# Attention scores for 64 queries at a time instead of 128

**Profile.** One profiled execution on the slowest core, in us unless ns is written; L12 is line 12 of the kernel. 1 busy time (PEld: TensorE's weight loads), 2 busy tenths in 40 slices (PEclk: granted clock), 3 DMA queues, 4 the chain that ended last, 5 costly groups with the idle time before them and its releaser, 6 DMA issues. The chain is left out here.

```text
span 1413.0 us, 21354 instructions
## 1 busy us (share of the span) xinstructions
PE 1394.3 (99%) x7261; PEld 1146.8 (81%) x7261; DVE 813.8 (58%) x1498; ACT 687.2 (49%) x1016; POOL 702.1 (50%) x613
## 2 busy tenths in 40 slices
PE   8999999999999999999999999999999999999997
PEld 7887888888888888888888888888888788887886
DVE  7655788777768867777677486770002900065660
ACT  5333443443443533434434312545666666666664
POOL 5552244354352453542343332476666866678763
PEclk9999999999999999999999999899999999999999
DMA  8544143252252242423322221263433964369541
GB/s 259 164 117 150 47 110 92 55 135 73 70 124 73 68 131 68 122 65 60 75 60 46 67 75 68 90 231 83 96 91 92 247 161 97 79 144 252 141 116 27
DMA packets 212679, 152.54 MB, mean 108 GB/s; under 512 B 142812, under 2 KB 175580, under 8 KB 212448
## 3 DMA queue, kind: packets, MB, share of 16 engines
q1 hardware_dynamic: 71488, 99.20, 22.3%
q10 hardware_dynamic: 133056, 33.05, 14.0%
q0 software_dynamic: 8032, 18.93, 4.1%
HBM read 92.34 MB, written 29.43 MB: 86 GB/s over the span
## 5 line engine op out<-in xcount | busy, mean ns | idle before, releaser
L852 PE MATMUL h_ps<-x_hi_in,weight_parts 128*128 128x512 f32 x1144 | 373.6, 390 | 0.0
L1858 POOL TENSOR_TENSOR g_lo<-g_full,g_hi 128x512 fp32r<-128x512 f32 x144 | 202.3, 1405 | 335.6 <-ACT g_hi L1543 335.5
L868 PE MATMUL y_ps<-weight_parts,g_hi 128*128 128x512 f32 x1152 | 359.7, 393 | 1.7 <-POOL g_lo L1858 1.7
L868 PEld LDWEIGHTS y_ps<-weight_parts,g_hi 128*128 128x128 f32 x1152 | 213.0, 188 | 47.4 <-issue 1.9
L852 PEld LDWEIGHTS h_ps<-x_hi_in,weight_parts 128*128 128x128 f32 x1144 | 214.8, 188 | 44.4
L975 PE MATMUL y_ps<-weight_parts,x_hi_in 128*128 (+1 forms) x1032 | 244.7, 393 | 0.6 <-issue 0.4
L1543 ACT ACTIVATE g_hi<-g_full 128x512 fp32r<-128x512 f32 x144 | 90.9, 632 | 302.3 <-PE y_ps L868 210.2
L975 PEld LDWEIGHTS y_ps<-weight_parts,x_hi_in 128*128 128x128 f32 x1032 | 194.8, 189 | 42.1 <-issue 1.9
L868 PE MATMUL y_ps<-weight_parts,g_lo 128*128 128x512 f32 x576 | 224.5, 390 | 0.0
L852 PE MATMUL h_ps<-x_lo_in,weight_parts 128*128 128x512 f32 x572 | 222.6, 389 | 0.0
L1164 DVE TENSOR_SCALAR g_full<-h_ps,alpha 128x512 f32<-128x512 f32 x144 | 107.9, 749 | 193.0 <-PE h_ps L852 190.3
(11 more groups left out here) (233 smaller groups left out, 1798.7 us busy)
## 6 DMA issues: line engine op xcount, KB each, us to landing
shared<-in_w SPq DMA_DIRECT2D x8, 2048.0 KB
emb_all<-in_w SPq DMA_DIRECT2D x8, 2048.0 KB
y_dram<-y_rows SPq DMA_DIRECT2D x9, 1024.0 KB, 4.3
shared<-in_q SPq DMA_DIRECT2D x34, 256.0 KB, 2.9
shared<-in_v SPq DMA_DIRECT2D x29, 288.0 KB
x_dram<-shared SPq DMA_DIRECT2D x32, 256.0 KB, 3.2
y_rows<-x_dram SPq DMA_DIRECT2D x32, 256.0 KB, 5.0
shared<-in_k SPq DMA_DIRECT2D x26, 288.0 KB, 3.5
```

The costliest lines, as they stand in the source:

```text
L852: mm = pe.matmul(h_ps[:, f % 2, :], w[:, k, f * P:(f + 1) * P], x[:, k, :], start=(n == 0), stop=(n == 3 * DC - 1))
L868: mm = pe.matmul(y_ps[:, j, :], a[:, f % 2, j * P:(j + 1) * P], w[:, f, :], start=(f == 0 and n == 0), stop=(f == FC - 1 and n == 2))
L1858: pool.tensor_tensor(gl[:, f % 2, :], g_full[:, f % 2, :], gh[:, f % 2, :].bitcast(F32), ALU.subtract).then_inc(gl_done, 1)
```

**Timings so far.**

| what | value |
|---|---|
| time, median of 3 runs | 1419.3 us (1415.51 to 1419.96) |
| the profiled execution's span | 1413.0 us |
| TensorE matmul busy | 1394.3 us, 99% of the span, 7261 instructions |
| TensorE weight load busy | 1146.8 us, 81% |
| VectorE busy | 813.8 us, 58% |
| ScalarE busy | 687.2 us, 49% |
| GpSimd busy | 702.1 us, 50% |
| whole score steps in the dense stage (L768, 64*128, 448 instructions) | 31.2 us busy |
| cut score steps (L768, 64*64, 128 instructions) | 2.9 us busy |

**Task.**

```python
# attention: batch 8, heads 8, sequence 576, head size 64, pool 8 -> 72 keys
k_p = k.reshape(B, H, Sp, pool, D).mean(axis=3)
v_p = v.reshape(B, H, Sp, pool, D).mean(axis=3)
scores = scale * np.matmul(q, k_p.transpose(0, 1, 3, 2))
scores = scores - np.max(scores, axis=-1, keepdims=True)
attn = np.exp(scores)
attn = attn / (np.sum(attn, axis=-1, keepdims=True) + 1e-09)
out = np.matmul(attn, v_p)
# dense network: 4608 tokens, 512 -> 2048 -> 512
h = x @ w_in
x = (np.maximum(h, 0.0) + alpha * np.minimum(h, 0.0)) @ w_out
# experts: the expert is the largest of x's cosines with 8 vectors
h = np.maximum(x[mask] @ w1[e], 0.0)
out[mask] = gate_w[mask, None] * (h @ w2[e])
```

**Change tried.**

`quarters` takes the place of `spans` in the loop that computes the scores: every half step of 64 queries gets a matmul of its own, in every step. The number of matmuls of a whole step goes from 8 to 16, each with 64 columns of weights (queries) instead of 128. The same numbers go to the same places. The four steps that cross a batch boundary are issued as before, and so are the value products, which go on using `spans`.

```diff
+QT = 64
...
+def quarters(s):
+
+    return [(b, n, n + QT) for b, first, end in spans(s) for n in range(first, end, QT)]
...
                     for i in range(2):
                         half = slice(HD * i, HD * (i + 1))
-                        for b, first, end in spans(s):
+                        for b, first, end in quarters(s):
                             mm = pe.matmul(out[first:end, i, p * KEYS:(p + 1) * KEYS], q_at(s)[half, p, first:end],
                                            ksum[half, b % 2, p, :], start=True, stop=True)
                 mm.then_inc(scored, 1)
```

**Effect.** The kernel now needs 0.91% less time.

The kernel with the change takes 1405.18 us (median of 4 runs, 1401.41 to 1408.7); the kernel before, beside it, 1419.55 us (4 runs, 1415.51 to 1419.96). The ratio is 0.9909, with a 95% interval of 0.9884 to 0.9934: faster by 0.9%, 14.4 us between the medians. The forecast was 1408.0 us, with a range of 1404.0 to 1412.0.

The account below looks back on a forecast made before the run. The prediction took TensorE to bound the kernel where the change acts (busy 1394.3 of 1413.0 us). It summed 1419.3 - 10.9 (dense stage) - 0.4 (front) = 1408.0 us, range 1404.0 to 1412.0.

Parts of the forecast that it names:

- The price of a step: Score matmuls up to the second layer: 1.05 us whole, 0.66 us cut at 64 queries, so 0.39 us saved per step.
- 28 x 0.39 = 10.9 us in the dense stage: Dense stage: 28 whole steps each save 0.39 us, 10.9 us in all, since TensorE has no slack there.
- The feeders: Dense stage: engines supplying TensorE can follow, as ScalarE waits 210.2 us for it; taking back some gain would give up to 1413 us.
- 0.4 us from the start: Four whole steps at the front, where TensorE runs filler transposes and waits: 0.4 of their 1.6 us counted as saved.
- The way to be slower that was named: Score steps: doubled instructions not overlapping, 66 ns each, 2.1 us a step, kernel 1449 us; chance of slower 0.02.

**Why the prediction was right.**

**The cause.** The kernel is faster because TensorE, which is the path through the dense stage, computes the scores of a step in 0.66 us instead of 1.05. It does so because matmuls that follow each other now fall on four tiles of the array instead of two, and the work of one overlaps that of the next. This is shown by leaving the matmuls as they are and changing only their order. What overlaps, the weight loads or the streams, the runs do not tell apart. The cost of one step, from its first score to the next layer's matmul:

| tiles | one tile at a time | two in turn | four in turn |
|---|---|---|---|
| 64 x 128, 16 instructions | 1.54 us | 1.05 us (before) | |
| 64 x 64, 32 instructions | 1.56 us | 0.96 us | 0.66 us (after) |

With one tile at a time the cut is worth nothing: 96 ns for a wide instruction, 49 ns for a narrow one, and twice as many of them. Both stream the same 72 elements, so in that order halving the width of the weights halved the price; the length of the stream was not varied. With two tiles in turn the narrow ones gain 0.09 us. The remaining 0.30 us of the 0.39 appear only when the halves of the columns and of the rows follow each other. With either of the two put one after the other the whole kernel went back to where it was: 1418.17 us with the columns apart and 1416.92 us with the rows apart, against 1418.23 us before (ratio 1.0005, 0.9986 to 1.0024, for both).

**The price of a step was read from the kernel before.** The forecast took 1.05 and 0.66 us from a whole step and from one that crosses a batch boundary and is cut there already, and expected every step to take the latter. The profile after has 0.66 or 0.67 us in every step. This was the step of the argument that carried it: the change turns 32 steps into a form that the profile already held four times, between the same neighbours.

**28 x 0.39 = 10.9 us in the dense stage.** It shrank by 10.0 us (867.9 to 857.9), and by 10.7 us with the start left whole. In the first case TensorE waits 0.6 us longer for GpSimd in that stage (one wait of 2.0 instead of 1.4 us), in the second 0.6 us less, so the sum holds to within a microsecond and no closer. The feeders kept up: they had waited for TensorE before and still do, ScalarE 204.0 us instead of 210.2.

**0.4 us from the start.** This gain was not there. With the start cut alone the kernel did not move (1418.41 against 1418.23 us), and the first dense matmul comes 1.5 us later in the mean of five profiles than in three without the cut, behind key loads that land later. In the two profiles of before and after it costs 1.6 us. One of the five starts as early as the three, so a true cost of the cut is not shown, and why the loads are later is not settled.

**The rest is scatter, most of it of the clock.** 10.0 less 1.6 is 8.4 us; the profiled executions differ by 13.4. The 5.0 us between lie in the experts' stage, where the profile of before has TensorE at 1.2 GHz for some 10 us and that of after does not. Executions of one kernel differ by as much: over 28 executions of the kernel before, the mean granted clock ran from 0.991 to 0.998 and the time from 1412.02 to 1422.12 us, and three of four executions with the change had 0.995 or 0.996. The experts' stage also scatters without the clock: with only the dense stage cut its profile has 7.9 us of one wait for ScalarE there. Multiplying each execution's span with its mean clock takes much of the clock's share out. The means are then 1410.0 us before (28 runs), 1398.5 with the change (4), 1400.6 with the dense stage cut alone (7), 1411.1 with the start cut alone (10), and 1410.3 and 1409.4 with columns or rows apart (10 each). Single executions still differ by some 2 us each (standard deviation 2.1 over the 28, 3.4 over the seven), so these means are good to about a microsecond. By this measure the change is worth 11.5 us and the start nothing or a little less than nothing.

**How much of the hit is luck.** The forecast saving was 11.3 us. The medians of four executions differ by 14.4 us; against the median of 28 (1418.23) it is 13.1, and with the clock taken out 11.5. The price of the step and its count were right. That the time came out 2.8 us under the forecast and not over it, though the gain at the start was missing, is the scatter of the experts' stage and no merit of the prediction.

**The way to be slower that was named** was that the doubled instructions would not overlap and cost 66 ns each, 2.1 us a step and 1449 us in all. The mechanism is real, its size was too large: issued one tile at a time an instruction costs 49 ns, a step 1.56 us and the kernel 1440.46 us (one run, beside 1415.52 us before).

**The size of the overlap** was expected wrongly in the tests that changed the order. It was taken as full: an instruction would hold its tile for 82 ns (0.66 us for 32 instructions on four tiles), so two tiles in turn would need 1.31 us. Measured alone an instruction takes 49 ns; two tiles in turn bring it to 30 ns, four to 20.6 (0.66 us / 32), not to 24 and 12.

The Trainium skill, page "TensorEngine Tiling (Array Packing)", section "Key Properties", says that different tiles can execute weight loads and matmuls in parallel. The runs agree in kind: 1.56, 0.96 and 0.66 us for the same 32 instructions on one, two and four tiles in turn. The Trainium skill, page "TensorE: Matmul & The Clock Gate", section "The mechanism", says that a weight load overlaps with matmuls in flight only when its group of rows differs. By that rule the order with the rows apart, whose neighbours differ in the columns alone, would have no such overlap; it takes 0.96 us, the same as the order with the columns apart. One tile at a time takes 1.56 us. The measurement decides: tiles that differ in columns alone are enough for the gain here, though the time of a step does not tell loads from streams.

**What to carry to other kernels.**

Where a kernel has many small matmuls with few rows and a short stream (here 64 rows, 128 columns of weights and 72 elements; other shapes were not run), try to cut them so that neighbours in the instruction order fall on different tiles of rows and of columns. Twice as many instructions were cheaper here by more than a third (0.66 us instead of 1.05), but only in the order that alternates all four tiles. And look first whether the kernel already holds the new form at some edge case: its rows gave the price of a step to 0.01 us, the effect on the neighbours included, where the estimates of overlap missed by a third of a microsecond and more.

**What the runs showed of the hardware that was not expected.**

- Overlap between tiles is partial. The same 32 fp32 instructions (64 by 64, 72 elements) take 49 ns each on one tile at a time, 30 ns on two and 20.6 ns on four, and it makes no difference whether the two differ in rows or in columns (0.96 us for a step either way).
- On one tile at a time an instruction's time went with the number of weight columns (96 ns for 128, 49 ns for 64), though both stream 72 elements.
- In the execution profiled before, the granted clock fell to 0.50 for about 10 us after short transposes and products with 8 columns, with TensorE busy at least 4.7 of every 5 us in the records; that cost 5 of the 13.4 us between the two profiled executions. The profile after runs the same instructions up to there at the same distances (1.10, 1.57 and 2.67 us behind the first product with 8 columns in both) and keeps the full clock, so the records of TensorE alone do not say when it falls.
